# A separate schedule for the second unit of a gated linear attention fused with two feed-forward layers, the first unit's diagonal on VectorE, and first loads by halves

### Which function is being tuned?

```python
f = 1.0 / (1.0 + np.exp(-f_logit))
for t in range(S):
    state = f[:, :, t, :, None] * state + np.einsum('bhd,bhe->bhde', k[:, :, t], v[:, :, t])
    y[:, :, t] = np.einsum('bhd,bhde->bhe', q[:, :, t], state)
x = y.transpose(0, 2, 1, 3).reshape(B * S, H * D)      # 3072 tokens of 384
h = x @ w_in                                           # first feed-forward
g = np.where(h >= 1, h, np.where(h <= -1, 0.0, (h + 1) ** 2 / 4))
x = g @ w_out
g = x @ w_gate                                         # second feed-forward
out = (g * (1.0 / (1.0 + np.exp(-g))) * (x @ w_val)) @ w2_out
```

### What was edited?

The tables of places become a plan for each unit. The usual plan keeps the old numbers for units 2 to 5. Unit 0's plan has its diagonal sum, sigmoid and gating at the same two places, and VectorE places its diagonal, in two instructions for the whole unit; one small Sigmoid is put at the head of ScalarE's program. Unit 1 is no longer shifted by 3: its places -9 to -1 (the product, the sum, and nothing of the placement) are at h = 15 to 23 of the part ahead, and its diagonal is placed by ScalarE at h = 0, 2, 3, 4 of the first feed-forward; its sigmoids come at 3 and 4 and its 14 steps at 6 to 21. The loads of unit 0 are issued group 0 first and then group 1. The splits of w_in come at every second place from 4 instead of every third from 6.

```diff
-H_OWN = (-9, -8)
-H_DIAG = (-8, -7)
-H_PLACE = (-6, -5, -4, -3)
-H_SIGMOID = (-2, -1)
-H_GATED = (-1, 0)
-H_STEP = (1, 3, 5, 7, 8, 9, 10, 12, 13, 14, 15, 17, 18, 19)
...
-LATE = 3
+USUAL = Plan(own=(-9, -8), diag=(-8, -7), place=(-6, -5, -4, -3), sigmoid=(-2, -1), gated=(-1, 0),
+             step=(1, 3, 5, 7, 8, 9, 10, 12, 13, 14, 15, 17, 18, 19), last_merge=21,
+             y=(21, 21, 22, 22), y_out=(21, 22, 22, 23), tk=(23, 23, 24, 24), tk_out=(24, 24, 25, 25),
+             kv=25, state=26, state_place=27)
+SECOND = Plan(own=(-9, -8), diag=(-8, -7), place=(0, 2, 3, 4), sigmoid=(3, 4), gated=(4, 5),
+              step=(6, 8, 9, 10, 11, 12, 13, 14, 16, 17, 18, 19, 20, 21), last_merge=22,
+              y=(23, 23, 24, 24), y_out=(23, 24, 24, 25), tk=(25, 25, 26, 26), tk_out=(26, 26, 27, 27),
+              kv=27, state=28, state_place=29)
+FIRST = USUAL._replace(diag=(-3, -2), sigmoid=(-3, -2), gated=(-3, -2))
+PLANS = [FIRST, SECOND] + [USUAL] * (UNITS - 2)
...
     if m < 0:
-        return [(0, h)] + [(1, p) for p in range(H_FIRST, H_FIRST + 3) if h == HS - 1]
+        return [(0, h)] + [(1, p) for p in range(H_FIRST, 0) if h == p + HS - 8]
     now = []
     if m + 1 < UNITS:
-        p = h - LATE if m == 0 else h
-        if m == 0 and h == 0:
-            now += [(1, i) for i in range(H_FIRST + 3, p)]
-        now.append((m + 1, p))
+        now.append((m + 1, h))
...
-        load_tok(0)
-        sp.dma_start(eye[:, :], ident).then_inc(const_in, 16)
-        load_f(0)
-        load_q(0)
-        load_k(0)
-        sp.dma_start(mask[:, :], masks).then_inc(mask_in, 16)
+        for g in range(2):
+            load_tok(0, (g,))
+            load_f(0, (g,))
+            if g == 0:
+                sp.dma_start(eye[:, :], ident).then_inc(const_in, 16)
+            load_q(0, (g,))
+            load_k(0, (g,))
+            if g == 0:
+                sp.dma_start(mask[:, :], masks).then_inc(mask_in, 16)
...
         def attention(a, h):
             for b in range(B):
-                if H_PLACE[b] == h:
+                if a > 0 and PLANS[a].place[b] == h:
                     place_diag(a, b)
...
+        act.wait_ge(cleared, 3)
+        act.activation(act_tmp[:, 0, 0:1], state_apart[:, 0, 0:1], ACT.Sigmoid)
         act.wait_ge(const_in, 16)
-        act.wait_ge(cleared, 3)
...
-            if h >= 6 and h % 3 == 0 and (h - 6) // 3 < W1N:
-                split_w1((h - 6) // 3)
+            if h >= 4 and h % 2 == 0 and h // 2 - 2 < W1N:
+                split_w1(h // 2 - 2)
...
+        def place_diag(a, g):
+            if g == 0:
+                dve.wait_ge(const_in, 16)
+            dve.wait_ge(diag_done, 2 * a + g + 1)
+            d = diag[:, g * BP:(g + 1) * BP].rearrange("p (x a) -> p x a", a=1).broadcast_to([P, BP, P])
+            i = eye[:, :].rearrange("p (a t) -> p a t", a=1).broadcast_to([P, BP, P])
+            o = group(scores, g).rearrange("p x e t -> p (x e) t")
+            dve.tensor_tensor(o, i, d, ALU.mult).then_inc(diag_placed, 2)
...
         def attention(a, h):
             for g in range(2):
-                if H_GATED[g] == h:
+                if PLANS[a].diag[g] == h:
+                    sum_own(a, g)
+                    if a == 0:
+                        place_diag(a, g)
+                if PLANS[a].gated[g] == h:
                     gated(a, g)
-                if H_DIAG[g] == h:
-                    sum_own(a, g)
```

More of the change, by code:

```diff
@@ L1 @@
+from collections import namedtuple
 from contextlib import ExitStack
@@ L47, with steps_at @@
 HS = 32
-H_OWN = (-9, -8)
-H_DIAG = (-8, -7)
-H_PLACE = (-6, -5, -4, -3)
-H_SIGMOID = (-2, -1)
-H_GATED = (-1, 0)
-H_STEP = (1, 3, 5, 7, 8, 9, 10, 12, 13, 14, 15, 17, 18, 19)
[L54 to L61, removed]
-H_FIRST = -9
-LATE = 3
+H_FIRST = -9
+Plan = namedtuple("Plan", "own diag place sigmoid gated step last_merge y y_out tk tk_out kv state state_place")
+USUAL = Plan(own=(-9, -8), diag=(-8, -7), place=(-6, -5, -4, -3), sigmoid=(-2, -1), gated=(-1, 0),
[8 more added lines that the diff above has]
+PLANS = [FIRST, SECOND] + [USUAL] * (UNITS - 2)
 THIRDS = (((0, 0),), ((R // 2, 0), (R, 1)), ((R + R // 2, 1),))
 Q = P // 4
-def ladder(h):
-    return [k for k in range(STEPS) if H_STEP[k] == h]
+def steps_at(a, h):
+    return [s for s in range(STEPS) if PLANS[a].step[s] == h]
 def turns(m, h):
     if m < 0:
-        return [(0, h)] + [(1, p) for p in range(H_FIRST, H_FIRST + 3) if h == HS - 1]
+        return [(0, h)] + [(1, p) for p in range(H_FIRST, 0) if h == p + HS - 8]
     now = []
     if m + 1 < UNITS:
-        p = h - LATE if m == 0 else h
-        if m == 0 and h == 0:
-            now += [(1, i) for i in range(H_FIRST + 3, p)]
-        now.append((m + 1, p))
+        now.append((m + 1, h))
     if m + 2 < UNITS and h - HS >= H_FIRST:
@@ L224, in _, with load_f, load_q, load_k @@
     def _(sp):
-        def load_f(a):
+        def load_f(a, gs=(0, 1)):
             if a > 0:
                 sp.wait_ge(filled, fill(a, 0))
-            for g in range(2):
+            for g in gs:
                 sp.dma_start(group(gates, g), f[a][:, g * BP // 2:(g + 1) * BP // 2]).then_inc(f_in[g], 16)
-        def load_q(a):
+        def load_q(a, gs=(0, 1)):
             if a > 0:
                 sp.wait_ge(filled, fill(a - 1, TK0))
-            for g in range(2):
+            for g in gs:
                 sp.dma_start(group(queries, g), q[a][:, g * BP // 2:(g + 1) * BP // 2]).then_inc(q_in[g], 16)
-        def load_k(a):
+        def load_k(a, gs=(0, 1)):
             if a > 0:
                 sp.wait_ge(filled, fill(a - 1, KV0))
-            for g in range(2):
+            for g in gs:
                 sp.dma_start(group(keys, g), k[a][:, g * BP // 2:(g + 1) * BP // 2]).then_inc(k_in[g], 16)
-        def load_tok(a):
+        def load_tok(a, gs=(0, 1)):
             if a > 0:
                 sp.wait_ge(diag_done, 2 * a)
-            for g in range(2):
+            for g in gs:
                 sp.dma_start(tok_group(q_tok, g), tok_group(qt[a], g)).then_inc(qt_in[g], 16)
@@ L406, in attention @@
         def attention(a, h):
-            for s in ladder(h):
+            for s in steps_at(a, h):
                 level(a, s)
             for b in range(B):
-                if H_Y[b] == h:
+                if PLANS[a].y[b] == h:
                     outputs(a, b)
@@ L413, in attention @@
                 for b in range(B):
-                    if H_TK[b] == h:
+                    if PLANS[a].tk[b] == h:
                         turn_keys(a, b)
-                if h == H_KV:
+                if h == PLANS[a].kv:
                     for g in range(2):
@@ L521, in place_diag @@
                 act.wait_ge(diag_done, 2 * a + b // 2 + 1)
-            if b == 0 and a > 0:
+            if b == 0:
                 act.wait_ge(filled, fill(a - 1, TK0))
@@ L572, in attention @@
             for b in range(B):
-                if H_PLACE[b] == h:
+                if a > 0 and PLANS[a].place[b] == h:
                     place_diag(a, b)
             for g in range(2):
-                if H_SIGMOID[g] == h:
+                if PLANS[a].sigmoid[g] == h:
                     sigmoid(a, g)
-            for s in ladder(h + 1):
+            for s in steps_at(a, h + 1):
                 copy_right(a, s)
             for b in range(B):
-                if H_Y_OUT[b] == h:
+                if PLANS[a].y_out[b] == h:
                     split_y(a, b)
@@ L584, in attention @@
                 for b in range(B):
-                    if H_TK_OUT[b] == h:
+                    if PLANS[a].tk_out[b] == h:
                         take_keys(a, b)
-                if h == H_STATE_PLACE:
+                if h == PLANS[a].state_place:
                     place_state(a)
@@ L775, in attention @@
             for g in range(2):
-                if H_GATED[g] == h:
+                if PLANS[a].diag[g] == h:
[3 more added lines that the diff above has]
+                if PLANS[a].gated[g] == h:
                     gated(a, g)
-                if H_DIAG[g] == h:
-                    sum_own(a, g)
-            for s in ladder(h - 1):
+            for s in steps_at(a, h - 1):
                 take_level(a, s)
-            for s in ladder(h):
+            for s in steps_at(a, h):
                 scale_q(a, s)
-            if h == H_LAST_MERGE and 0 < a < UNITS - 1:
+            if h == PLANS[a].last_merge and 0 < a < UNITS - 1:
                 decay_state(a)
-            if h == H_STATE and a < UNITS - 1:
+            if h == PLANS[a].state and a < UNITS - 1:
                 for g in range(2):
@@ L893, in attention @@
             for g in range(2):
-                if H_OWN[g] == h:
+                if PLANS[a].own[g] == h:
                     own(a, g)
-            for s in ladder(h):
+            for s in steps_at(a, h):
                 if s < STEPS - 2 or a < UNITS - 1:
```

### Where does the old version spend its time?

One profiled execution on the slowest core, in us unless ns is written; L12 is line 12 of the kernel. 1 busy time (PEld: TensorE's weight loads), 2 busy tenths in 40 slices (PEclk: granted clock), 3 DMA queues, 4 the chain that ended last, 5 costly groups with the idle time before them and its releaser, 6 DMA issues.

```text
span 1082.9 us, 19234 instructions
## 1 busy us (share of the span) xinstructions
PE 1013.7 (94%) x7816; PEld 828.0 (76%) x7816; DVE 539.7 (50%) x743; ACT 454.3 (42%) x840; POOL 449.7 (42%) x368
## 2 busy tenths in 40 slices
PE   1484999999999999999999999999999999999997
PEld 1473778778777877877788888888888888888886
DVE  3965894885688388659736532222223222232221
ACT  6456647544753665375336532222122221222221
POOL 1856982764475366537526522212121221212121
PEclk9666999999999999999999999999999999999999
DMA  9323005202400600130043100010010010000000
GB/s 358 153 86 130 1 2 166 79 2 75 159 13 2 215 31 1 44 115 30 2 176 131 45 30 30 1 59 1 1 59 1 1 59 1 30 1 1 30 1 29
DMA packets 17367, 63.52 MB, mean 59 GB/s; under 512 B 1920, under 2 KB 2176, under 8 KB 16512
## 3 DMA queue, kind: packets, MB, share of 16 engines
q1 hardware_dynamic: 17280, 62.30, 15.9%
HBM read 52.85 MB, written 9.44 MB: 58 GB/s over the span
## 4 chain that ended last, share of the span: by engine, by line
PE 85%; issue 5%; ACT 4%; DVE 3%; POOL 2%; DMA 0%; POOLq 0%; ACTq 0%; SPq 0%; DVEq 0%
PE acc L447 11%; PE acc L448 10%; PE acc L449 10%; PE bank L474 7%; PE bank L473 7%; PE bank L475 7%; PE bank L346 6%; PE hid L433 6%; PE hid L434 5%; PE hid L435 5%; ACT scores L527 2%; PE hid L474 2%; PE hid L475 2%; PE hid L473 2%; PE bank L378 2%
## 5 line engine op out<-in xcount | busy, mean ns | idle before, releaser
L929 POOL TENSOR_TENSOR g_lo<-prod,g_hi 128x512 fp32r<-128x512 f32 x72 | 93.1, 1293 | 347.4 <-ACT g_hi L652 347.4
L922 POOL TENSOR_TENSOR g_lo<-act_tmp,g_hi 128x512 fp32r<-128x512 f32 x96 | 140.0, 1459 | 182.0 <-ACT g_hi L613 182.0
L827 DVE TENSOR_TENSOR sig<-sig,bank 128x512 f32<-128x512 f32 x72 | 49.5, 688 | 275.4 <-ACT sig L646 275.4
L740 DVE COPY_PREDICATED scores<-mask,bank 64x512 f32<-64x512 int32 x144 | 134.5, 934 | 32.7 <-PE bank L346 31.0
L652 ACT CAST g_hi<-prod 128x512 fp32r<-128x512 f32 x72 | 44.7, 621 | 247.8 <-PE acc L449 247.8
L433 PE MATMUL hid<-x_hi,win_hi 128*128 128x512 f32 x288 | 119.1, 414 | 16.1 <-DVE act_tmp L815 16.1
L882 POOL TENSOR_TENSOR keys<-keys,gates 128x512 f32<-128x512 f32 x82 | 108.0, 1317 | 57.5 <-PE bank L346 46.1
L613 ACT CAST g_hi<-act_tmp 128x512 fp32r<-128x512 f32 x96 | 59.5, 620 | 166.0 <-DVE act_tmp L815 166.0
L346 PEld LDWEIGHTS bank<-right_q,keys 128*64 128x64 f32 x2304 | 79.9, 148 | 62.4 <-issue 59.8
L346 PE MATMUL bank<-right_q,keys 128*64 128x64 f32 x2304 | 89.6, 236 | 39.6 <-ACT right_q L548 36.3
L447 PE MATMUL acc<-g_hi,wout_hi 128*128 128x512 f32 x288 | 116.9, 406 | 4.7 <-POOL g_lo L922 4.7
(11 more groups left out here) (79 smaller groups left out, 1858.7 us busy)
## 6 DMA issues: line engine op xcount, KB each, us to landing
gates<-in_f_dram SPq DMA_DIRECT2D x12, 512.0 KB, 5.4
queries<-in_q_dram SPq DMA_DIRECT2D x12, 512.0 KB, 4.9
keys<-in_k_dram SPq DMA_DIRECT2D x12, 512.0 KB, 4.8
values<-in_v_tok_dram SPq DMA_DIRECT2D x6, 1024.0 KB, 8.2
q_tok<-in_q_tok_dram SPq DMA_DIRECT2D x12, 384.0 KB, 8.1
k_tok<-in_k_tok_dram SPq DMA_DIRECT2D x12, 384.0 KB, 8.3
x_dram<-x_out SPq DMA_DIRECT2D x6, 768.0 KB, 3.2
x_raw<-x_dram SPq DMA_DIRECT2D x6, 768.0 KB, 5.5
```

The source lines that it names most:

```text
L740: last = dve.copy_predicated(o, level_mask(li, half), t[rows(half), :].rearrange("p (x b r) -> p x b r", x=BP, r=m))
L922: pool.tensor_tensor(g_lo[:, c % RING, :], act_tmp[:, 2 + c % 2, :], g_hi[:, c % RING, :].bitcast(F32), ALU.subtract).then_inc(g_lo_done, 1)
```

### How long did it take before?

| | |
|---|---|
| time, median of 3 (us) | 1084.7 (1084.51 to 1086.18) |
| the profiled execution's own time (us) | 1084.7 |
| its span (us) | 1082.9 |
| TensorE matmuls busy | 1013.7 us, 94% of the span |
| VectorE busy | 539.7 us, 50% |
| ScalarE busy | 454.3 us, 42% |
| GpSimd busy | 449.7 us, 42% |
| chain that ended last, by engine | PE 85%, issue 5%, ACT 4%, DVE 3%, POOL 2% |

### What happened to the run time?

The kernel now needs 0.59% less time.

| | before | after |
|---|---|---|
| time, median (us) | 1085.38 (1084.51 to 1086.18, 5 runs) | 1078.87 (1078.47 to 1079.59, 5 runs) |
| ratio to before | 1 | 0.9941, 95% interval 0.9927 to 0.9956 |
| span of the profiled execution (us) | 1082.9 | 1076.7 |
| first take of a level by VectorE starts at (us) | 26.03 | 20.82 |
| first output matmul of unit 0 (ladder done) | 67.07 | 67.37 |

What follows compares the result with a forecast made beforehand. TensorE is nearly always busy from about 100 us, so its arrival there and later losses count. Gains of 3.4 us before the feed-forward and 8 to the fifth chunk, summed as 11.5, less 1.5, gave 1074.7 us, range 1069.5 to 1080.

Steps and rivals of the forecast that it cites:

- The first take at about 19 us, 7 sooner: Ahead of unit 0's ladder: placements of 2.4 us each on VectorE, overlapping the loads, bring its first take from 26.03 to about 19.
- Four us back in the ladder, so the feed-forward starts 3.4 us sooner: Unit 0's ladder: unit 1's sums, products and two more weight splits take back 4 us; feed-forward starts at 74, not 77.45.
- The third chunk at 81 us instead of 97.9: First feed-forward: only 2.4 us of unit 1's placements precede the first square, not 9.45, shortening TensorE's 16.06 us wait.
- 8 us left at the fifth chunk: First feed-forward, counted to the fifth chunk: the shorter third-chunk wait, after later losses, gains 8 us.
- some 5 lost to the other three quarters of the placements: First feed-forward: remaining placements and the sigmoids stand between the next squares and splits, costing TensorE some 5 us.
- 2.2 owed for two ladder steps: By the fifth chunk, two ladder steps, 2.2 us of TensorE, are still owed to later.
- 1.5 us lost to the packed steps of unit 1: Unit 1's seven steps at places 8 to 14 fall on a GpSimd busy 9.84 of 10 us, costing 1.5 us.
- the first term: Ahead of the feed-forward: the earlier first take, less 4 us back in the ladder, starts the feed-forward 3.4 us sooner.

### Why was the prediction right in direction and too large?

**Main cause.** "The ladder" below is unit 0's, from VectorE's first take of a level to the first output matmul. The kernel is 6.5 us faster because unit 0's ladder starts 5.2 us sooner: with the new head of the program alone (loads by halves, VectorE placing unit 0's diagonal, early Sigmoid) the kernel took 1078.9 us against 1084.5 before, as fast as the whole change, and the feed-forward started at 70.5 us instead of 77.5. The other half, unit 1's own plan with the w_in splits packed closer, alone took 1084.4 us, the same as before. It wins 6.5 to 6.8 us behind the start of the feed-forward and loses as much ahead of it, because what it moves forward lands on the one stretch where VectorE is the limit (before, it was busy 40.1 of the ladder's 41.0 us). In the whole change the two show crossed: the head's lead is eaten in the ladder, and the gain is visible at TensorE's wait before the third chunk, 2.6 instead of 16.1 us.

The prediction was 1074.7 us (range 1069.5 to 1080); measured were 1078.87, a gain of 6.5 us where 10 were forecast. Point by point:

- **The first take at about 19 us, 7 sooner: too early.** It came at 20.82, 5.2 sooner. The cost of a placement on VectorE was right (2.29 us, 2.4 forecast). One thing left out is the load of group 1: with the loads by halves its tokens land later, GpSimd's second product starts at 12.68 instead of 8.26 us, and the second sum, placement and gating follow one behind another until 19.0. The other is the scaling of the queries that stands ahead of the take: it took 1.99 us beside GpSimd's key scaling, and not 0.69.
- **Four us back in the ladder, so the feed-forward starts 3.4 us sooner: this is the step that failed.** The feed-forward started 0.16 us later than before. The miss of 3.6 us has three main parts: the first take came 1.8 us later than forecast, the ladder took 46.55 us instead of 41.04, so 5.5 us went back and not 4, and 7 less 4 is 3, not 3.4. The prediction added up the busy time of what was moved, with two more weight splits where there are three; it left out that VectorE's own instructions get longer beside GpSimd's, and that the two engines wait for each other. Of the 6.5 us between this ladder and the shortest one measured (40.05), the products and sums of unit 1 cost 3.2 (with them behind the ladder it took 43.34) and the packed weight splits 3.3 (with the old spacing as well, 40.05). Moving the sums alone brought 1.6 us of the 3.2.
- **The third chunk at 81 us instead of 97.9: right in its length, half of its reason left out.** From the feed-forward's start to the third chunk the forecast was 7 us, and it took 7.0 (77.61 to 84.62); before it took 20.45. The prediction put the wait down to the placements. A quarter of them (2.47 us) stands ahead of the first square instead of 9.45 us, but that is 7.0 of the 13.4 us: with all four put back it took 14.0. The other 6.5 us are gone because the products and sums no longer come after the feed-forward's start.
- **8 us left at the fifth chunk: near, by misses that cancel.** The prediction's own terms (13.4 us won, some 5 lost to the other three quarters of the placements, 2.2 owed for two ladder steps) add up to 6, not to 8. VectorE's clamp of the fifth chunk came 10.3 us sooner (102.96 against 113.22), so the other placements cost 3.0 us and not 5, and by then one ladder step of TensorE (1.1 us) was owed and not two. In the prediction's terms that is 9.3 us.
- **1.5 us lost to the packed steps of unit 1: right in kind, too small.** With the owed step counted the lead was 9.2 us at the fifth chunk and 6.4 at unit 1's second chunk, so 2.8 us were lost. TensorE's waits for GpSimd's `g_lo` grew by 3.2 us up to unit 1's second chunk (1.8 to 5.0).

With 3.4 us replaced by -0.16, 8 by 9.3 and 1.5 by 2.8, the sum becomes about 6.4; measured 6.5. The last two misses cancel, and that is luck; what is left is the first term.

**Why the splits cost VectorE time.** VectorE's scaling of the queries takes 0.69 us when no GpSimd instruction runs beside it. Beside a weight split on GpSimd it takes up to 2.3 us, and beside GpSimd's key scaling up to 2.0. The timeline of after, 43 to 46 us:

```profile
43.33 1.83 POOL L914 TENSOR_TENSOR win_lo<-win_raw,win_hi 128x768 fp32r<-128x768 f32 x1
43.38 2.32 DVE L731 TENSOR_TENSOR queries<-queries,gates 128x512 f32<-128x512 f32 x1
45.11 1.59 POOL L892 TENSOR_TENSOR keys<-keys,gates 128x512 f32<-128x512 f32 x1
45.73 0.70 DVE L748 COPY_PREDICATED scores<-mask,bank 64x512 f32<-64x512 int32 x1
```

VectorE's instruction starts 0.05 us behind GpSimd's and ends 0.54 us behind its end (45.70 against 45.16). The trace of before shows the same distance with a later start:

```profile
45.41 1.81 POOL L904 TENSOR_TENSOR win_lo<-win_raw,win_hi 128x768 fp32r<-128x768 f32 x1
...
46.16 1.60 DVE L723 TENSOR_TENSOR queries<-queries,gates 128x512 f32<-128x512 f32 x1
```

It ends at 47.76, GpSimd's at 47.22. In these two its start does not matter, only GpSimd's end. Of the 13 scalings in the ladder of before, nine end 0.54 or 0.55 us behind a GpSimd instruction. One did not wait: at 66.24 us the scaling took 0.69 us, though GpSimd's key scaling had started 0.13 us ahead of it and ran on:

```profile
66.11 1.74 POOL L882 TENSOR_TENSOR keys<-keys,gates 128x512 f32<-128x512 f32 x1
66.24 0.69 DVE L723 TENSOR_TENSOR queries<-queries,gates 128x512 f32<-128x512 f32 x1
```

The copy under the mask at 45.73 us, which reads its data from PSUM, took 0.70 us beside GpSimd's key scaling. The measurement that isolates this is the pair of kernels that differ only in the spacing of the splits: the same 47 VectorE instructions in the ladder were busy 39.09 us with the old spacing and 42.38 with the packed one, 3.2 of the 3.3 us in its scalings of the queries, and the ladder grew by the same 3.3 us.

The Trainium skill, page "SBUF — State Buffer", section "Summary: rules for kernel authors", says that when a VectorE instruction has two SBUF inputs and a GpSimd instruction reads SBUF, the second one to issue is held until the first is done. The trace agrees for most of the scalings, with 2.32 us instead of 0.69 and an end 0.54 us behind GpSimd's, and not for the one at 66.24 us by its recorded starts.

**What it was not.** TensorE's pace does not set the ladder. With the new head alone its 383 matmuls in the ladder were busy 25.20 us, and with unit 1's products and sums behind the ladder and the splits at their old spacing 382 of them were busy 22.31 us, and the ladder took 40.06 and 40.05 us. In the changed kernel TensorE was busy 23.45 us, and with all four placements put back ahead of the first square 25.21, and the ladder took 46.55 and 46.58. The spreading of unit 1's placements over four places carries only a part of the result: with all four put back, and all else as in the changed kernel, it took 1081.0 us, 2.2 more (3.0 more by each one's distance from a run of the kernel before beside it).

**What stays open.** The three parts of the new head (loads by halves, the placement on VectorE, the early Sigmoid) were not tried one by one. With the head alone the feed-forward started 6.9 us sooner, of which 5.1 are the first take's; the ladder was 1.0 us shorter as well, as much as VectorE's scalings of the queries in it were (16.22 us before, 15.3 with the head alone), and why these fell otherwise against GpSimd's instructions is not shown. With VectorE's sums alone moved behind the ladder, the time fell to 1075.6 us; of the 3.3 us by which the feed-forward started sooner in that trace, 1.6 are in the ladder and 1.4 in the output matmuls behind it, which ran at their fast pace sooner. What decides when they become fast was not tried.

### What carries over to other kernels?

Before filling an engine's idle time with work from elsewhere, look which engine limits that stretch and what shares its memory path: GpSimd had some 7 us to spare in a ladder of 41 us, and 9 us of work put there (three splits and two products) lengthened the ladder by some 5 us: 3.3 by holding VectorE's instructions beside the splits, 1.6 for the products. A change of two halves is best timed half by half: here one half made all of the gain, and the other nothing as it stood; with only the products and sums of unit 1 moved behind the ladder, the whole took 1074.8 us, 9.7 below before. And work moved out of a tight stretch must not land in front of something else: the old spacing of the splits shortened the ladder by 3.3 us and yet made the kernel some 3 us slower, as the products for the next unit then waited behind the last splits.

### What did the runs show of the hardware?

- A VectorE instruction that multiplies two SBUF tensors ended 0.54 us behind the GpSimd instruction that it ran beside, whether it had started 0.05 or 0.75 us behind it: 2.32 and 1.60 us instead of 0.69. Nine of the 13 such instructions in the ladder of the kernel before ended so, and one of them did not although GpSimd's had started 0.13 us ahead of it.
- The Sigmoid at the head of ScalarE's program put the table load at 0.73 us, where ScalarE was idle; before there were two, of 1.28 us each, at 8.04 and at 18.80, both on the way to the ladder.
- The same 24 output matmuls took 1.5 us or 0.84. With all four of unit 1's placements put back ahead of the first square, the recorded granted clock is 1.00 (of 2.4 GHz) from 50 to 72 us, and yet each of the first three groups took 1.5 us. So the recorded clock and the durations do not always agree, and the argument above goes by durations and busy times. The groups in that kernel's timeline, and then its stretch:

```profile
67.97 1.51 PE L376 MATMUL bank<-scores,values 128*32 128x128 f32 x24 [2.01 <-DVE queries L731]
...
69.65 1.53 PE L376 MATMUL bank<-scores,values 128*32 128x128 f32 x24
...
71.36 1.53 PE L376 MATMUL bank<-scores,values 128*32 128x128 f32 x24
```

```profile
50.00:72.00 22.00, 11.92 (x173) 10.89 (x177) 18.30 (x33) 8.22 (x13) 17.81 (x15) 1.00 0.01 2
```
